# A sparse-attention and mixture-of-experts kernel: row indices on another engine, sums per tile, a fixed table of early places

## Chip, cores, metric

One core of one Trainium2 chip. The metric is the device time of one execution in microseconds (us); three runs of the kernel before gave 916.04, 916.60 and 919.87 us, a median of 916.60.

## What is computed

Attention over 4 batches and 8 heads of 576 tokens with 64 values each. Of each row of 576 scores only the 32 largest are kept. Its output, 512 values per token, goes into a mixture of 8 experts (512 to 1024 to 512), of which each token uses one:

```python
    scores = scale * np.matmul(q, k.transpose(0, 1, 3, 2))
    kth = np.partition(scores, -top_k, axis=-1)[..., -top_k:-top_k + 1]
    mask = scores >= kth
    scores = np.where(mask, scores, -1000000000.0)
...
            if s == 0 or local_gate[b, s] < 0.5:
                e = fresh_e
            else:
                e = prev_e if prev_e >= 0 else fresh_e
...
            h = np.maximum(x[b, s] @ w1[e], 0.0)
            out[b, s] = p[e] * (h @ w2[e])
```

Between the two stand a softmax over the kept scores, its product with v, and the heads laid side by side as x; `fresh_e` is the expert with the largest logit, `p` the softmax of the logits.

## The kernel before

**Tiles, groups, steps.** Attention is cut into 144 tiles of 128 query rows, and three tiles make a group: 48 groups, six for each of the eight values of `r`. A tile's 576 scores are folded into the larger and the smaller of each of 288 pairs. VectorE finds the 32 largest by eights: `best` (MAX8, L1089) and `strike` (MATCH_REPLACE8, L1092), four rounds on the larger halves and two on the smaller ones. At the start of a group it makes the larger halves (`larger_halves`, one TENSOR_TENSOR at L1103) and, right behind them, the threshold `kth` of the group before.

**The step around a threshold.** Each engine's order is written out by hand. In the step of a group with number k within r, GpSimd (`mask`) waits for `kth` and makes `edge` (`edges`, L1536), then `guard_sums`, then `subtract` of tiles 0 and 1 (L1541), then `smaller_halves` of the next group (L1515: sum of both halves less the larger), `subtract` of tile 2, `early_moves`, and `sums` of the group after the next (L1508, one operation over three tiles), then `biases` and `add_logits`. `subtract` waits for ScalarE's `below` (L836), and ScalarE's exponential (L843) for `subtract`. VectorE waits for `smaller_halves` ahead of its last two rounds. TensorE's step is: scores of a tile two groups ahead (L446), values of the group before (L485), scores, early place 0, turn of tile 0 (transposes, L456), scores, `turn_back` (L502), turn of tile 1, early place 1, turn of tile 2. ScalarE copies scores from PSUM (`take`, L828), turned tiles (`take_pT`, L851) and the results of the early parts in the same order.

**Early tiles.** When a batch's attention is done, its routing is found beside the next batch, and up to 64 tokens per expert and batch are put through their expert early: twelve tiles, four after each of the first three batches (rounds b = 0, 1, 2). A tile is cut into "turn" (transposes of gathered rows, L577) and eight portions. Portions 0 and 1 are the first half of the first product (L595), 2 turns the hidden values of that half (L588) and starts the second half, 3 ends it, 4 turns those and starts the second product (L604), 5, 6 and 7 go on with it. Portion 0 needs ScalarE's copy of "turn", 2 its copy of 1, 4 its copy of 3, 6 its copy of 4. Portion 7 ends with the turn of the next tile. `early_parts` spreads the list of portions evenly over the places of a round (24, 24 and 14 places, at two places per step, steps q = 4 to 15, 16 to 27 and 28 to 34), so that up to three fall into one place. Step q belongs to group q + 12. The last tile's portions (`LAST`) lie partly behind the table, among the attention's last steps.

**The indices of the early rows.** TensorE sums them (L547), ScalarE copies them (`take_rows`, L880) in step k = 3, and VectorE makes from them, at (k, rnd) = (4, 1) of its own order, `early_f` (L1335), `early_in` (L1336), `early_out` (L1338) and `early_gate` (L1339). GpSimd waits for them in `early_moves` of step q = 12 b + 3 and then gathers the rows of two tiles by indirect DMA (L1480). Results are scattered likewise (L1486).

After attention come the routing of all other tokens and the experts' main loop (from about 735 us).

## Time and profile before

| | us |
|---|---|
| median of three runs | 916.60 |
| the profiled execution | 917.19 |
| its span in the trace | 915.3 |
| TensorE busy | 758.8 (83%) |
| VectorE busy | 707.3 (77%) |
| GpSimd busy | 519.6 (57%) |
| ScalarE busy | 513.0 (56%) |
| L1089 MAX8, 864 times | 338.8 |
| L1092 MATCH_REPLACE8, 576 times | 249.2 |

In the profile PE is TensorE, DVE is VectorE, ACT is ScalarE, POOL is GpSimd, and PEld is TensorE's weight load. Busy shares are means over stages with different limits: VectorE is busy nine tenths and more of nearly every fortieth of the span up to about 660 us, TensorE from about 250 us on. An idle time is given with the instruction whose end released the engine. A row of a timeline may merge several instructions of one line (x8), and its length then spans them all.

### The profile page before, as it was taken

What the parts mean: (1) busy time and instruction counts of PE and PEld (TensorE: products, weight loads), DVE (VectorE), ACT (ScalarE), POOL (GpSimd) and SP (SyncE); (2) the same over time, 40 slices, a digit from 0 to 9 for tenths busy, and PEclk for the clock granted to TensorE, in tenths of its full rate; (3) what the DMA queues carried; (4) which work ended last, traced back from release to release, by engine and by line L of the source; (5) the groups of instructions that cost most, each with busy time, mean ns of one, the idle gap of its engine ahead of it and who ended that gap; (6) DMA issues with size and microseconds to landing.
All of it is one profiled execution on the core that took longest, in us unless ns stands there. A gap on an engine that the chain in (4) does not pass through costs nothing.

```text
span 915.3 us, 17305 instructions
## 1 busy us (share of the span) xinstructions
PE 758.8 (83%) x4434; PEld 402.7 (44%) x4435; DVE 707.3 (77%) x2393; ACT 513.0 (56%) x1089; POOL 519.6 (57%) x554
## 2 busy tenths in 40 slices
PE   3675767766699989896999998789988799999995
PEld 1343544444354544453444444334444344444442
DVE  6999999999999999999999999988984621010100
ACT  2767677756488777665777776557676211111110
POOL 2766777675668777675876866566765111111110
PEclk7679688787599999988999998989999899999998
DMA  3091101030137565665667676628669644755810
GB/s 131 8 408 46 54 1 54 3 104 15 63 142 294 210 242 214 270 251 204 237 223 303 235 278 255 243 78 322 254 250 360 268 161 171 276 211 216 342 61 25
DMA packets 23466, 171.21 MB, mean 187 GB/s; under 512 B 5259, under 2 KB 6539, under 8 KB 15184
## 3 DMA queue, kind: packets, MB, share of 16 engines
q10 hardware_dynamic: 6624, 96.47, 26.8%
q1 hardware_dynamic: 12912, 62.43, 18.2%
q0 software_dynamic: 3840, 11.28, 3.6%
q8 instruction: 36, 0.59, 0.3%
q14 instruction: 54, 0.44, 0.1%
HBM read 160.73 MB, written 10.75 MB: 187 GB/s over the span
## 4 chain that ended last, share of the span: by engine, by line
PE 37%; DVE 27%; issue 22%; ACT 8%; POOL 2%; DMA 1%; ACTq 1%; DVEq 0%; POOLq 0%
DVE top L1089 14%; DVE pair L1092 9%; PE ps L754 8%; PE ps L759 8%; PE ps L595 4%; PE ps L604 4%; PE ps L456 4%; PE ps L485 3%; ACT p_sb L836 2%; ACT p_sb L843 2%; PE ps L446 2%; ACT pT_sb L851 1%; PE ps L744 1%; DVE pair L1103 1%; PE ps L588 1%
## 5 line engine op out<-in xcount | busy, mean ns | idle before, releaser
L1089 DVE MAX8 top<-pair 128x8 f32<-128x288 f32 x864 | 338.8, 447 | 16.4 <-POOL pair L1515 15.9
L1092 DVE MATCH_REPLACE8 pair<-top,pair 128x288 f32<-128x288 f32 x576 | 249.2, 442 | 0.0
L1541 POOL TENSOR_TENSOR p_sb<-s_sb,p_sb 128x576 f32<-128x576 f32 x143 | 200.3, 1416 | 56.1 <-ACT p_sb L836 56.1
L456 PE MATMUL ps<-id_sb,p_sb 128*128 128x128 f32 x720 | 121.2, 305 | 95.0 <-ACT p_sb L843 94.7
L851 ACT ACTIVATE pT_sb<-ps 128x640 f32<-128x640 f32 x144 | 101.5, 705 | 111.8 <-PE ps L456 110.0
L456 PEld LDWEIGHTS ps<-id_sb,p_sb 128*128 128x128 f32 x720 | 87.6, 156 | 158.6 <-issue 158.3
L836 ACT ACTIVATE p_sb<-s_sb,edge 128x576 f32<-128x576 f32 x143 | 100.3, 765 | 72.5 <-POOL edge L1536 72.4
L446 PE MATMUL ps<-qk_sb 64*128 64x288 f32 (+1 forms) x640 | 120.6, 497 | 6.0 <-DMA qk_sb<-in_qk 4.2
L1422 DVE TENSOR_SCALAR moe<-ps 128x512 f32<-128x512 f32 x22 | 15.2, 692 | 138.6 <-PE ps L754 138.6
L1508 POOL TENSOR_TENSOR pair<-s_sb 128x864 int32<-128x864 int32 x48 | 103.6, 2159 | 32.1 <-ACT s_sb L828 29.4
L485 PE MATMUL ps<-pT_sb,v_sb 128*64 128x64 f32 (+5 forms) x1152 | 104.3, 335 | 12.0 <-ACT pT_sb L851 12.0
L595 PE MATMUL ps<-w_sb,moe 128*64 128x512 f32 x384 | 96.1, 630 | 20.5 <-issue 14.6
L843 ACT ACTIVATE p_sb<-p_sb,nmax 128x576 f32<-128x576 f32 x144 | 110.7, 769 | 1.0 <-POOL p_sb L1541 1.0
L1515 POOL TENSOR_TENSOR pair<-pair 128x864 int32<-128x864 int32 x48 | 100.3, 2090 | 0.3 <-DVE pair L1092 0.3
L828 ACT ACTIVATE s_sb<-ps 128x576 f32<-128x576 f32 x144 | 92.4, 642 | 12.7 <-PE ps L446 11.1
L485 PEld LDWEIGHTS ps<-pT_sb,v_sb 128*64 128x64 f32 x1152 | 71.8, 152 | 56.9 <-issue 45.2
L604 PE MATMUL ps<-w_sb,moe 128*64 128x512 f32 x384 | 92.6, 615 | 0.0
L1600 POOL DMA_INDIRECT out<-moe,now_out x11 | 11.2, 1021 | 134.7 <-ACT moe L1041 134.7
L754 PE MATMUL ps<-w_sb,moe 128*128 x176 | 79.4, 594 | 1.2 <-DVE moe L1416 0.9
L759 PE MATMUL ps<-w_sb,moe 128*128 x176 | 79.2, 592 | 0.0
L1034 ACT ACTIVATE moe<-ps 128x512 f32<-128x512 f32 x22 | 13.1, 597 | 97.6 <-PE ps L744 97.6
L1536 POOL TENSOR_SCALAR edge<-kth 128x3 f32<-128x3 f32 (+1 forms) x48 | 10.9, 228 | 92.2 <-DVE kth L1117 91.5
(155 smaller groups left out, 808.4 us busy)
## 6 DMA issues: line engine op xcount, KB each, us to landing
w_sb<-in_w ACTq DMA_DIRECT2D x46, 2048.0 KB, 10.8
w_sb<-in_w SPq DMA_DIRECT2D x18, 2048.0 KB, 11.4
qk_sb<-in_qk SPq DMA_DIRECT2D x15, 864.0 KB, 4.7
v_sb<-in_v SPq DMA_DIRECT2D x16, 320.0 KB, 4.6
x_dram<-w_sb SPq DMA_DIRECT2D x3, 1024.0 KB, 15.0
qk_sb<-in_qk SPq DMA_DIRECT2D x2, 432.0 KB, 3.7
x_dram<-w_sb SPq DMA_DIRECT2D x1, 768.0 KB, 14.3
x_dram<-w_sb SPq DMA_DIRECT2D x6, 64.0 KB, 14.9
```

The lines of the kernel that those rows point to most:

```text
L446: mm = pe.matmul(ps[o, bank + half, 0:HALF], qk_sb[d, a, two, q], qk_sb[d, a, two, S:S + HALF], start=True, stop=True)
L456: mm = pe.transpose(ps[:, bank + c // 4, (c % 4) * P:(c % 4 + 1) * P], p_at(n % GROUP)[:, c * P:(c + 1) * P], id_sb[:, :])
L485: mm = pe.matmul(ps[D * low:D * low + D, 4, q], v_sb[:, a, two, chunk, :], pT_sb[:, chunk, q], start=c == 0, stop=c == 2)
L595: mm = pe.matmul(ps[o, bank, :], xT_sb[:, t % 2, c, o], w_sb[:, at:at + 512], start=c == 0, stop=c == DC - 1)
L604: mm = pe.matmul(ps[o, 6, :], hT_sb[:, f, o], w_sb[:, at:at + MODEL], start=f == 0, stop=f == FC - 1)
L754: return pe.matmul(ps[:, 1 + half, :], xT_sb[:, par, k, :], w_sb[:, bass.ds(at1 + (k * F + half * 512), 512)], start=k == 0, stop=k == DC - 1)
L759: return pe.matmul(ps[:, 5 + par, :], hT_sb[:, f, :], w_sb[:, bass.ds(at1 + (DC * F + f * MODEL), MODEL)], start=f == 0, stop=f == FC - 1)
L836: act.activation(p_at(j)[:, 0:S], s_at(n % RING), ACT.Relu, bias=edge[:, k % 2, j:j + 1], scale=-STEEP).then_inc(masked, 1)
L843: act.activation(p_at(j)[:, 0:S], p_at(j)[:, 0:S], ACT.Exp, bias=nmax[:, k % 2, j:j + 1], accum_out=psum[:, k % 2, j:j + 1]).then_inc(p_do ...
L1089: dve.max(top_at(g, j, low, rnd), half_at(g, j, low, rnd)).then_inc(chain, 1)
L1092: dve.match_replace(half_at(g, j, low, rnd + 1), top_at(g, j, low, rnd), half_at(g, j, low, rnd), NEG).then_inc(chain, 1)
L1541: pool.tensor_tensor(p_at(j)[:, 0:S], s_at((GROUP * k + j) % RING), p_at(j)[:, 0:S], ALU.subtract).then_inc(added, 1)
```

## The change

- `sums` is called per tile. The sum of tile 0 stands ahead of `subtract(0)`, that of tile 1 ahead of `subtract(2)`, that of tile 2 behind `early_moves`. `smaller_halves` moves ahead of `subtract(1)`.
- The indices are made by GpSimd (`early_rows`, five operations with waits between them) at the start of the `early_moves` of step q = 12 b + 3. The gates are copied by ScalarE in `take_rows`. TensorE no longer waits for the gates before a turn.
- `early_parts` is a table written out: in the first two rounds six places (three steps) per tile, with portions (0, 1), (2), (3), (4), (5, 6), (7); the first tile of a round has its "turn" alone in a place and (2, 3) in one. The third round has a denser table of 14 places. Portion 0 of the last tile moves from place (34, 1) to behind it.

```diff
@@ -188,7 +188,8 @@
         rank_sb = ranked[:, BLOCKS:2 * BLOCKS, :]
-        rows_sb = ranked[:, 2 * BLOCKS + 1, :]
+        rows_sb = ranked[:, 2 * BLOCKS + 1, 0:TER]
+        used_sb = ranked[:, 2 * BLOCKS + 1, TER:2 * TER]
...
@@ -309,15 +310,18 @@
         def early_parts():
+
+            spread = [[(0, 1), (2,), (3,), (4,), (5, 6), (7,)]] * TER
+            first = [("turn",), (0, 1), (2, 3), (4,), (5, 6), (7,)]
+            dense = [[("turn",), (0, 1), (2, 3), (4, 5), (6, 7)], [(0,), (1,), (2, 3), (4, 5), (6, 7)],
+                     [(0, 1), (2, 3), (4, 5, 6), (7,)]]
             table = {}
             for b in range(ROUNDS_E):
-                start, last = 2 * GROUPS * b + FROM, b == ROUNDS_E - 1
-                stop = (STEPS - 1, 0) if last else (2 * GROUPS * (b + 1) + FROM, 0)
-                at = [(q, j) for q in range(start, STEPS) for j in range(SLOTS) if (q, j) < stop]
-                parts = [("turn", TER * b)] + [(c, t) for t in range(TER * b, TER * (b + 1) - last) for c in range(CHUNKS)]
-                for n, part in enumerate(parts):
-                    table.setdefault(at[n * len(at) // len(parts)], []).append(part)
-            table.setdefault((STEPS - 2, SLOTS - 1), []).append((0, LAST))
+                at = SLOTS * (2 * GROUPS * b + FROM)
+                for n, places in enumerate(dense if b == ROUNDS_E - 1 else [first] + spread[1:]):
+                    for part in places:
+                        table[divmod(at, SLOTS)] = [(c, TER * b + n) for c in part]
+                        at += 1
             return table
@@ -571,8 +575,6 @@
                     pe.wait_ge(ehT_done, 2 * t)
-                if t % TER == 0:
-                    pe.wait_ge(early_row_gate, t // TER + 1)
                 for c in range(DC):
@@ -678,7 +680,8 @@
             values(r, k - 1)
-            early_first(LAST, 0, 6, range(2, DC))
+            early_part(0, LAST)
+            early_part(1, LAST)
             turn(r, GROUP * k)
@@ -877,7 +880,8 @@
                 act.wait_ge(early_rows_ps, b + 1)
-                act.activation(rows_sb, ps[:, 3, 0:E], ACT.Copy).then_inc(early_rows_in, 1)
+                act.activation(early_gate[:, b * TER:(b + 1) * TER], ps[:, 3, TER:2 * TER], ACT.Copy)
+                act.activation(rows_sb, ps[:, 3, 0:TER], ACT.Copy).then_inc(early_rows_in, 1)
@@ -917,7 +921,7 @@
                     if t % TER == 0:
-                        act.wait_ge(early_row_gate, t // TER + 1)
+                        act.wait_ge(early_rows_in, t // TER + 1)
                     if t > 1:
@@ -1328,15 +1332,6 @@
                         dve.tensor_copy(left[:, :], left_f[:, :]).then_inc(left_ready, 1)
-                elif (k, rnd) == (4, 1):
-                    t = slice(b * TER, (b + 1) * TER)
-                    rows = rows_sb
-                    dve.wait_ge(early_rows_in, b + 1)
-                    step(dve.tensor_scalar(early_f[:, t], rows[:, 0:TER], float(SKIP), None, ALU.add))
-                    dve.scalar_tensor_tensor(out=early_in[:, t], in0=early_f[:, t], scalar=float(SKIP),
-                                             in1=early_f[:, t], op0=ALU.is_lt, op1=ALU.mult).then_inc(early_row_in, 1)
-                    dve.tensor_copy(early_out[:, t], early_f[:, t]).then_inc(early_row_out, 1)
-                    dve.tensor_copy(early_gate[:, t], rows[:, TER:2 * TER]).then_inc(early_row_gate, 1)
@@ -1474,6 +1469,18 @@
+            def early_rows(b):
+                t = slice(b * TER, (b + 1) * TER)
+                pool.wait_ge(early_rows_in, b + 1)
+                pool.tensor_scalar(early_f[:, t], rows_sb, float(SKIP), None, ALU.add).then_inc(early_found, 1)
+                pool.wait_ge(early_found, 3 * b + 1)
+                pool.tensor_scalar(used_sb, early_f[:, t], float(SKIP), None, ALU.is_lt).then_inc(early_found, 1)
+                pool.tensor_copy(early_out[:, t], early_f[:, t]).then_inc(early_row_out, 1)
+                pool.wait_ge(early_found, 3 * b + 2)
+                pool.tensor_tensor(early_f[:, t], early_f[:, t], used_sb, ALU.mult).then_inc(early_found, 1)
+                pool.wait_ge(early_found, 3 * b + 3)
+                pool.tensor_copy(early_in[:, t], early_f[:, t]).then_inc(early_row_in, 1)
+
             def early_gather(t):
@@ -1490,6 +1497,7 @@
                     if q == 2 * GROUPS * b + FROM - 1:
+                        early_rows(b)
                         pool.wait_ge(early_row_in, b + 1)
@@ -1501,16 +1509,16 @@
-            def sums(g):
-
-                a, b = (x.bitcast(I32) for x in halves_at(g))
-                hold(pool, evac, BIAS + GROUP * (g + 1))
-                pool.tensor_tensor(pair[:, 2 + g % 2, :, :].bitcast(I32), a, b, ALU.add).then_inc(summed, 1)
+            def sums(g, j):
+
+                a, b = (x[:, j, :].bitcast(I32) for x in halves_at(g))
+                hold(pool, evac, BIAS + GROUP * g + j + 1)
+                pool.tensor_tensor(pair[:, 2 + g % 2, j, :].bitcast(I32), a, b, ALU.add).then_inc(summed, 1)
...
                 larger, smaller = (pair[:, at, :, :].bitcast(I32) for at in (0, 2 + g % 2))
-                hold(pool, summed, g + 1)
+                hold(pool, summed, GROUP * (g + 1))
                 hold(pool, upper_done, GROUP * (g + 1))
@@ -1545,14 +1553,20 @@
                         guard_sums(*before(r, k, 1))
+                    more = GROUPS * r + k + 2 < TILES // GROUP
+                    if more:
+                        sums(GROUPS * r + k + 2, 0)
                     subtract(0)
-                    subtract(1)
                     if not final:
                         smaller_halves(GROUPS * r + k + 1)
+                    subtract(1)
+                    if more:
+                        sums(GROUPS * r + k + 2, 1)
+                    if not final:
                         subtract(2)
                     early_moves(GROUPS * (r - 2) + k)
-                    if GROUPS * r + k + 2 < TILES // GROUP:
-                        sums(GROUPS * r + k + 2)
+                    if more:
+                        sums(GROUPS * r + k + 2, 2)
                     if k < GROUPS - 1:
@@ -1560,10 +1574,12 @@
-            sums(0)
+            for j in range(GROUP):
+                sums(0, j)
             smaller_halves(0)
             biases(0, 0)
-            sums(1)
+            for j in range(GROUP):
+                sums(1, j)
             for r in range(UNITS // 2):
...
             guard_sums(UNITS // 2 - 1, GROUPS - 1)
```

## Rows read from the trace of the kernel before

**Rows 1.** The profile's page: busy time by engine, then the chain that ended last by engine.

```profile
PE 758.8 (83%) x4434; PEld 402.7 (44%) x4435; DVE 707.3 (77%) x2393; ACT 513.0 (56%) x1089; POOL 519.6 (57%) x554
...
PE 37%; DVE 27%; issue 22%; ACT 8%; POOL 2%; DMA 1%; ACTq 1%; DVEq 0%; POOLq 0%
```

**Rows 2.** Groups of VectorE instructions by line: busy us, mean ns | idle before, releaser.

```profile
L1103 DVE TENSOR_TENSOR pair<-s_sb 128x864 f32<-128x864 f32 x47 | 58.6, 1247 | 2.5 <-ACT s_sb L828 2.5
...
L1336 DVE SCALAR_TENSOR_TENSOR early_in<-early_f 128x4 int32<-128x4 f32 x3 | 5.8, 1935 | 0.1
...
L1339 DVE COPY early_gate<-ranked 128x4 f32<-128x4 f32 x3 | 4.1, 1378 | 0.0
...
L1335 DVE TENSOR_SCALAR early_f<-ranked 128x4 f32<-128x4 f32 x3 | 2.6, 878 | 2.6 <-ACT ranked L880 2.6
```

**Rows 3.** VectorE in order of time, `larger_halves` only: start us, length us, instruction.

```profile
177.03 1.05 DVE L1103 TENSOR_TENSOR pair<-s_sb 128x864 f32<-128x864 f32 x1
...
190.02 1.04 DVE L1103 TENSOR_TENSOR pair<-s_sb 128x864 f32<-128x864 f32 x1
...
241.29 1.04 DVE L1103 TENSOR_TENSOR pair<-s_sb 128x864 f32<-128x864 f32 x1
...
363.88 1.04 DVE L1103 TENSOR_TENSOR pair<-s_sb 128x864 f32<-128x864 f32 x1
...
603.38 1.06 DVE L1103 TENSOR_TENSOR pair<-s_sb 128x864 f32<-128x864 f32 x1 [0.31 <-ACT s_sb L828]
...
679.58 1.06 DVE L1103 TENSOR_TENSOR pair<-s_sb 128x864 f32<-128x864 f32 x1 [0.66 <-ACT s_sb L828]
```

**Rows 4.** VectorE and GpSimd in order of time, around 229 us.

```profile
229.73 2.01 POOL L1515 TENSOR_TENSOR pair<-pair 128x864 int32<-128x864 int32 x1
...
229.83 1.93 DVE L1336 SCALAR_TENSOR_TENSOR early_in<-early_f 128x4 int32<-128x4 f32 x1
```

**Rows 5.** GpSimd and VectorE in order of time, around 295 us.

```profile
295.01 1.00 POOL L1480 DMA_INDIRECT moe<-x_dram,early_in  x1 [0.30 <-issue]
295.71 3.29 DVE L1103 TENSOR_TENSOR pair<-s_sb 128x864 f32<-128x864 f32 x1
296.04 2.03 POOL L1508 TENSOR_TENSOR pair<-s_sb 128x864 int32<-128x864 int32 x1
```

**Rows 6.** GpSimd by line: min/median/max ns; then groups: busy us, mean ns | idle before.

```profile
L1515 POOL TENSOR_TENSOR pair<-pair x48: 2007/2026/3072, 11.2 to 690.0; 128x864 int32<-128x864 int32 x48
...
L1541 POOL TENSOR_TENSOR p_sb<-s_sb,p_sb x143: 1397/1415/1438, 24.2 to 704.2; 128x576 f32<-128x576 f32 x143
...
L1508 POOL TENSOR_TENSOR pair<-s_sb 128x864 int32<-128x864 int32 x48 | 103.6, 2159 | 32.1 <-ACT s_sb L828 29.4
...
L1536 POOL TENSOR_SCALAR edge<-kth 128x3 f32<-128x3 f32 (+1 forms) x48 | 10.9, 228 | 92.2 <-DVE kth L1117 91.5
```

**Rows 7.** TensorE and ScalarE in order of time, start of the third early round.

```profile
594.89 0.78 ACT L843 ACTIVATE p_sb<-p_sb,nmax 128x576 f32<-128x576 f32 x1
...
596.88 3.57 PE L595 MATMUL ps<-w_sb,moe 128*64 128x512 f32 x8 [7.31 <-issue]
...
606.31 0.66 PE L588 MATMUL ps<-id_sb,moe 128*128 128x128 f32 x4 [0.87 <-ACT moe L906]
...
608.77 0.77 PE L456 MATMUL ps<-id_sb,p_sb 128*128 128x128 f32 x5
```

**Rows 8.** One stretch: busy us (count) of PE, PEld, DVE, ACT, POOL; granted PE clock; DMA.

```profile
590.00:603.40 13.40, 6.33 (x28) 2.95 (x28) 13.09 (x48) 6.36 (x12) 7.65 (x7) 0.75 0.57 241
```

**Rows 9.** VectorE in order of time: its two longest waits for `smaller_halves`.

```profile
616.74 1.18 DVE L1089 MAX8 top<-pair 128x8 f32<-128x288 f32 x3 [3.71 <-POOL pair L1515]
...
692.21 1.54 DVE L1089 MAX8 top<-pair 128x8 f32<-128x288 f32 x4 [7.13 <-POOL pair L1515]
```

**Rows 10.** TensorE in order of time, the last step with early work.

```profile
698.58 1.94 PE L595 MATMUL ps<-w_sb,moe 128*64 128x512 f32 x8 [1.11 <-ACT moe L934]
700.44 0.77 PE L456 MATMUL ps<-id_sb,p_sb 128*128 128x128 f32 x5
```

More of the change, by code:

```diff
@@ L293, in build @@
         early_rows_ps = sem("early_rows_ps")
+        early_found = sem("early_found")
         early_row_in = sem("early_row_in")
         early_row_out = sem("early_row_out")
-        early_row_gate = sem("early_row_gate")
         ew1_in = sem("ew1_in")
```

## The prediction

> **What bounds the kernel now.** I read the page first, for who is busy and whose work lies on the chain that ended last. No engine is busy all the time: TensorE 83%, VectorE 77%, and the chain is 37% TensorE, 27% VectorE [rows 1]. So the bound changes with the stage, and the next view has to be in order of time. The starts of `larger_halves` on VectorE are a clock for that: one per group. Where no early tile runs, two of them lie 190.02 - 177.03 = 12.99 us apart [rows 3], and that is VectorE's own work, without a wait. Every interval above 12.99 us is loss, and it sits in three places.
>
> First, the step where the early rows' indices are made. VectorE's three costly operations there have 4 columns and yet take 1.94, 1.38 and 0.88 us, three times each, and it idles 2.6 us ahead of the first [rows 2]. Rows in order of time say why: `early_in`, begun at 229.83, ends when GpSimd's `smaller_halves` (229.73 + 2.01) does [rows 4].
>
> Second, the steps with early tiles. In the first round the nine intervals from 241.29 to 363.88 are 122.6 us long, 5.7 above nine times 12.99; in the third the five from 603.38 to 679.58 are 76.2 us, 11.2 above five times 12.99 [rows 3]. What I take from this is that the third round is the worst one.
>
> Third, what delays VectorE in that round. It waits for `smaller_halves` 3.71 us at 616.74 and 7.13 us at 692.21 [rows 9]. GpSimd isn't full there; it is behind ScalarE and TensorE. TensorE stood 7.31 us in early place 0 of the round's first step until 596.88, since "turn" and portion 0 share that place, and ScalarE copies "turn" only behind `below` and an exponential [rows 7]. Later it waits in places that hold two dependent portions: five times, 0.87, 0.70, 0.70, 0.87 and 1.11 us (the first in [rows 7], the last in [rows 10]), 4.25 us in all.
>
> **Part 1: indices off VectorE.** Removed are 3 x (1.94 + 1.38 + 0.88) = 12.6 us and 2.6 us of waiting, 15.2 us, all on an engine with no slack in those steps. GpSimd gets five operations of 3 or 4 columns at 0.23 us each [rows 6], and three waits between them at an estimated 0.2 us: about 1.7 us, three times. They stand ahead of two gathers (1.00 us one [rows 5]) and the last sum. What is queued behind them is that sum, `biases` and the next `edge`; who waits is ScalarE's `below`. GpSimd idles about 4.7 us before that `edge` now. VectorE comes to it 5 us earlier, so the cover is nearly used up: the next `larger_halves` now arrives while GpSimd is in its gathers. What that costs no row shows directly. The nearest ones: at 295.71 `larger_halves` came during a gather's last 0.3 us, was passed by GpSimd's sum at 296.04 and took 3.29 us in place of 1.04 [rows 5]. From below: it gets in at once, 0. From above: it is held through both gathers and the last sum, 3.1 us. I take 1.0 us, one gather, since GpSimd stops for some tenths between two gathers and VectorE is waiting by then. Net: 15.2 - 3.0 = 12.2 us; in the third round the chain is not VectorE's but that of `edge`, which gains 1 us less: 11.2 us.
>
> The Trainium skill ("SBUF — State Buffer", Who interferes with whom) says that a VectorE instruction with two SBUF inputs contends with a GpSimd instruction that reads SBUF, not with one that only writes it. A gather writes descriptors, so by this rule `larger_halves` would have gone ahead at 295.71; [rows 5] speak against it, though on 0.3 us of overlap only. By the rule the collision of part 1 costs 0 to 0.8 us; by the row up to 3.1. Its case is rival B, whose time is worked out from rows.
>
> **Part 2: sums per tile.** One operation of 864 columns takes 2.03 us, one of 576 columns 1.42 us [rows 6], so 0.61 us per 288 columns plus 0.2 fixed, 0.8 us for one tile: 2.4 us in place of 2.03 per group, some 0.3 us more of GpSimd. Between ends of 0 and 0.7 us I take 0.3. In quiet steps it is hidden by GpSimd's wait for `kth` (2 us and more); without that cover it would cost 46 x 0.3 = 14 us. The sum of tile 0 runs while `below` of tile 0 does (0.8 us), so it delays `subtract(0)` by nothing. `smaller_halves` comes one subtraction sooner, 1.42 us [rows 6]. It pays only where VectorE waits for it, that is in part 3. In the last group it needs no sum beside it, so all of it comes. In steps with scatter and gather, GpSimd's end stays where it is, so I expect the collisions with `larger_halves` (1.0 to 2.3 us, four in the first two rounds) to stay, at about 1.3 us each, and no gain from the split there.
>
> **Part 3: the timetable.** In the third round's first step, "turn" alone is in place 0. TensorE then goes on with the turn of tile 0 as soon as its exponential ends, 594.89 + 0.78 + 0.2 for the accumulator's read = 595.9, not 596.88, and doesn't do portion 0 first. Its clock is low there (0.75 granted in the stretch [rows 8]: portion 0 took 3.57 us, later ones 1.94 [rows 7, 10]). Counted on: turn 1.3, scores 1.3, `turn_back` 1.5 (these now bear the low clock), turn of tile 1 0.8, portions 0 and 1 3.9, turn of tile 2 0.8: 605.5, where the rows have 608.77 + 0.77 = 609.5 [rows 7]. 4.0 us earlier. From there on TensorE is full (6.9 us of attention and 6.5 to 9 us of early work a step, above 12.99), so what it saves comes through: the waits in dependent places after that, 0.70 + 0.70 + 0.87 + 1.11 = 3.4 us. Against it, the work up to the last turn of step 34 is one portion with its turns fuller (portion 2 in, portion 0 of `LAST` out): 0.6 us. At the turn of 700.44 [rows 10] that is 4.0 + 3.4 - 0.6 = 6.8 us. VectorE follows, since `smaller_halves` needs that same turn: its wait at 692.21 shrinks by about as much. Behind it portion 0 of `LAST`, 1.94 us [rows 10], now stands between the values and the turn of the last group, with nothing beside it: 6.8 - 1.9 = 4.9 us.
>
> In the first round, of the 5.7 us I keep 1.3 us of gain: the first step's stall is gone, but 17.5 us of early work per tile in three steps and three times 6.9 us are 38.2 us of 39.0, so that TensorE stays just behind, and the collisions stay. The second round I take at 1.1 us.
>
> **Sum.** 11.2 + 1.3 + 1.1 + 4.9 = 18.5 us. 917.2 - 18.5 = 898.7 us for the profiled execution, which lies 0.6 us above the median of 916.6; so 898 us.
>
> **Rivals.**
> A, the forecast: 898, with 893 to 904 as its own range (collisions 0.3 to 2 us each). Chance 0.50.
> B, gathers don't hold `larger_halves` up: 3 us of part 1 come back, and of the four collisions some 3 us more: 892. Against it, [rows 5]; for it, that those show 0.3 us of overlap only. Chance 0.14. (The Trainium skill's rule above speaks for it.)
> C, `larger_halves` is held through both gathers and the sum, 3.1 us in place of 1.0 three times (+6.3), and in the four steps with scatter and gather 2.8 in place of 1.3 (+6): 910. For it, the 3.29 us of [rows 5]. Chance 0.16.
> D, the timetable brings nothing, since TensorE is full in those steps whatever the order, and VectorE's waits return one portion later. Only part 1 is left: 917.2 - 11.2 = 906. Against it, the 7.31 us. Chance 0.12.
> E, slower: GpSimd already waits 29.4 us, eleven times, for ScalarE's copies of scores ahead of its sums [rows 6]. Now those waits would stand ahead of `subtract` and `smaller_halves`. If the copies of tiles 0 and 1 are the late ones, all of it goes into the loop kth, `subtract`, exponential, turn: 898.7 + 29.4 = 928. It decides from a copy of tile 1 that ends later than `subtract(1)`. Against it, both engines' order: the copy of tile 0 is ahead of `below`, that of tile 1 ahead of the turn, and the late one is tile 2's, whose sum stays last. Chance 0.08.
>
> The measurement can tell about 0.5%, 4.6 us. A, B and D are faster by more, C in part (910 is 7 us below, 912.0 the border): faster 0.83, same 0.10, slower 0.07. The range takes in A, B, D and C's middle: 890 to 910.5.
>
> **What would show it.** Part 1: no VectorE operation on `early_f`; the interval of that step 5 us shorter, and the length of the `larger_halves` behind it: 1.04 (B), about 2 (A), 4 (C). Part 2: single sums near 0.8 us; VectorE's idle time on `smaller_halves` (15.9 us now) down to half or less. Part 3: no stall of 4.8 to 7.3 us at a round's start, no wait for a copy in early places; the last turn of step 34 some 14 to 16 us earlier than 701.2, part 1's gains among them. If GpSimd idles ahead of sums of tile 0 or 1, E is true. If TensorE's clock falls in places where it was full, the count of part 3 is wrong.

## The result and the profile after

| | before | after |
|---|---|---|
| median of the runs side by side, us | 917.32 | 903.33 (four runs, 902.08 to 905.5) |
| the profiled execution, us | 917.19 | 902.08 |
| its span, us | 915.3 | 900.3 |

The ratio is 0.9849, with a 95% interval of 0.9825 to 0.9872: 1.5% faster. The profiled executions differ by 15.1 us, where the sum of the prediction had 18.5. The page comes first; its rows answer to [rows 1, 2, 6].

```profile
PE 763.5 (85%) x4434; PEld 407.8 (45%) x4435; DVE 688.2 (76%) x2381; ACT 516.1 (57%) x1092; POOL 539.9 (60%) x665
...
PE 43%; DVE 22%; issue 19%; ACT 6%; POOL 5%; DMA 3%; ACTq 1%; DVEq 0%; POOLq 0%
...
L1093 DVE MAX8 top<-pair 128x8 f32<-128x288 f32 x864 | 338.5, 447 | 15.1 <-POOL pair L1523 14.1
...
L1516 POOL TENSOR_TENSOR pair<-s_sb 128x288 int32<-128x288 int32 x144 | 124.2, 863 | 49.1 <-ACT s_sb L831 46.9
```

VectorE lost 19.1 us of work and GpSimd got 20.3. The chain has moved from VectorE to TensorE, and a DMA is now 3% of it. VectorE still waits 14.1 us for `smaller_halves` (L1523), where the prediction wanted the 15.9 us of before halved. The prediction's clock, the starts of `larger_halves`, shows where the 15.1 us come from. First VectorE in the kernel before, three starts that [rows 3] leave out; then the same instruction (L1107) after:

```profile
416.07 1.03 DVE L1103 TENSOR_TENSOR pair<-s_sb 128x864 f32<-128x864 f32 x1
...
538.35 1.04 DVE L1103 TENSOR_TENSOR pair<-s_sb 128x864 f32<-128x864 f32 x1
...
590.01 1.04 DVE L1103 TENSOR_TENSOR pair<-s_sb 128x864 f32<-128x864 f32 x1
```

```profile
236.97 1.04 DVE L1107 TENSOR_TENSOR pair<-s_sb 128x864 f32<-128x864 f32 x1
...
290.34 1.06 DVE L1107 TENSOR_TENSOR pair<-s_sb 128x864 f32<-128x864 f32 x1
...
355.38 1.04 DVE L1107 TENSOR_TENSOR pair<-s_sb 128x864 f32<-128x864 f32 x1
...
403.33 1.04 DVE L1107 TENSOR_TENSOR pair<-s_sb 128x864 f32<-128x864 f32 x1
416.32 1.19 DVE L1107 TENSOR_TENSOR pair<-s_sb 128x864 f32<-128x864 f32 x1
434.20 1.06 DVE L1107 TENSOR_TENSOR pair<-s_sb 128x864 f32<-128x864 f32 x1 [1.26 <-ACT s_sb L831]
...
525.97 1.04 DVE L1107 TENSOR_TENSOR pair<-s_sb 128x864 f32<-128x864 f32 x1
545.12 1.03 DVE L1107 TENSOR_TENSOR pair<-s_sb 128x864 f32<-128x864 f32 x1
...
574.79 1.04 DVE L1107 TENSOR_TENSOR pair<-s_sb 128x864 f32<-128x864 f32 x1
```

With 241.29 and 363.88 of [rows 3], the gain by stage is:

| stage | start before | start after | gain so far | gain in the stage | forecast |
|---|---|---|---|---|---|
| indices of round 1 | 241.29 | 236.97 | 4.3 | 4.3 | 4.1 |
| early work of round 1 | 363.88 | 355.38 | 8.5 | 4.2 | 1.3 |
| routing and indices of round 2 | 416.07 | 403.33 | 12.7 | 4.2 | 4.1 |
| early work of round 2 | 538.35 | 525.97 | 12.4 | -0.4 | 1.1 |
| routing and indices of round 3 | 590.01 | 574.79 | 15.2 | 2.8 | 4.1 |
| third round and all behind it | end | end | 15.1 | -0.1 | 3.9 |

The forecast column has Part 1's 12.2 us in three equal parts, 1.3 and 1.1 for the first two rounds, and 4.9 less the 1.0 for the later `edge` in the last row: 18.5 us. The early work of the first round gave three times what I wrote, that of the second and third nothing.

**What the early rounds lost.** `early_rows` runs on GpSimd from 234.38 to 235.59, 1.2 us where 1.7 was forecast, and the gather starts another 0.64 us behind it. GpSimd in order of time:

```profile
234.38 0.23 POOL L1475 TENSOR_SCALAR early_f<-ranked 128x4 f32<-128x4 f32 x1
...
235.40 0.19 POOL L1482 CAST early_in<-early_f 128x4 int32<-128x4 f32 x1
236.24 1.20 POOL L1487 DMA_INDIRECT moe<-x_dram,early_in  x1 [0.64 <-POOL early_in L1482]
...
289.69 1.07 POOL L1493 DMA_INDIRECT out<-moe,early_out  x1 [0.15 <-issue]
...
403.93 1.28 POOL L1487 DMA_INDIRECT moe<-x_dram,early_in  x1 [0.30 <-issue]
```

`larger_halves` at 236.97 began inside the gather of 236.24 and took 1.04 us; the one at 290.34 began inside the scatter of 289.69 and took 1.06. All of them lie between 1.03 and 1.27 us now, where before seven took 2.0 to 3.3. So neither a gather nor a scatter holds the operation up. The 3.29 us of [rows 5] go with GpSimd's sum: the operation ended at 299.00, 0.93 us behind the end of that sum, little less than the 1.04 us that it takes by itself. That is the rule of the Trainium skill ("SBUF — State Buffer", Who interferes with whom) which the prediction gave to rival B, and the trace agrees.

In rounds 2 and 3 a wait appears that wasn't there. ScalarE issues two weight loads of 2 MB at 402.78 and 403.14, between the two gathers of 402.55 and 403.93. The gathers landed 8.8 and 10.9 us after their issue (median 9.8); in the same place of the kernel before, 5.3. ScalarE's queue, its exponential, and TensorE in order of time:

```profile
402.78 0.34 ACTq L347 DMA_DIRECT2D w_sb<-in_w  x1
...
409.86 0.78 ACT L846 ACTIVATE p_sb<-p_sb,nmax 128x576 f32<-128x576 f32 x1
```

```profile
411.34 1.11 PE L579 MATMUL ps<-id_sb,moe 128*128 128x128 f32 x4 [4.32 <-DMA moe<-x_dram,early_in]
412.25 1.27 PE L460 MATMUL ps<-id_sb,p_sb 128*128 128x128 f32 x5
...
417.26 3.68 PE L597 MATMUL ps<-w_sb,moe 128*64 128x512 f32 x8
...
582.79 1.11 PE L579 MATMUL ps<-id_sb,moe 128*128 128x128 f32 x4 [4.51 <-DMA moe<-x_dram,early_in]
583.70 1.27 PE L460 MATMUL ps<-id_sb,p_sb 128*128 128x128 f32 x5
...
588.72 5.12 PE L597 MATMUL ps<-w_sb,moe 128*64 128x512 f32 x16
...
593.77 0.77 PE L460 MATMUL ps<-id_sb,p_sb 128*128 128x128 f32 x5
```

Most of the 4.32 us would have been idle anyway, since the turn behind it needs the exponential that ends at 410.7. The late gather itself puts the turn off by some 1.4 us, to 412.25. But TensorE has stood still, and what follows is slow: the turn takes 1.27 us (0.77 at 593.77), and portions 0 and 1 together 5.1 to 5.5 us, where two portions at the full clock take 3.65 (the row at 414.81 further down). The windows view says why; its columns are those of [rows 8]:

```profile
406.00:410.00 4.00, 1.02 (x9) 0.30 (x4) 4.00 (x16) 2.62 (x5) 3.58 (x9) 1.00 1.00 424
410.00:415.00 5.00, 3.66 (x15) 2.57 (x15) 5.00 (x21) 3.24 (x8) 5.00 (x4) 0.58 1.02 433
415.00:420.00 5.00, 5.00 (x19) 2.82 (x20) 5.00 (x16) 2.77 (x9) 3.43 (x5) 0.50 0.24 93
420.00:425.00 5.00, 4.80 (x35) 2.13 (x33) 5.00 (x21) 2.03 (x4) 0.69 (x3) 0.89 0.00 2
```

After a stretch in which TensorE was busy 1.02 of 4 us, it was granted 0.58 and then 0.50 of its clock, the level of 1.2 GHz, until its portions were nearly done.

The routing intervals have grown too, from 17.86 to 19.04 us (355.38 to 374.42) and from 17.21 to 19.15 (525.97 to 545.12). VectorE and GpSimd in order of time, first before, then after:

```profile
369.59 2.79 POOL L1541 TENSOR_TENSOR p_sb<-s_sb,p_sb 128x576 f32<-128x576 f32 x2 [0.79 <-ACT p_sb L836]
371.83 1.76 DVE L1306 TENSOR_TENSOR_SCAN placed<-reset,placed 1x576 f32<-1x576 f32 x1 [0.77 <-ACT reset L944]
```

```profile
357.50 0.20 DVE L1266 TENSOR_TENSOR lgs<-lg_all 128x36 f32<-128x36 f32 x1 [1.07 <-POOL lg_all L1469]
...
363.03 2.03 POOL L1523 TENSOR_TENSOR pair<-pair 128x864 int32<-128x864 int32 x1
...
363.85 2.42 DVE L1310 TENSOR_TENSOR_SCAN placed<-reset,placed 1x576 f32<-1x576 f32 x1 [0.77 <-ACT reset L948]
...
429.40 1.18 DVE L1093 MAX8 top<-pair 128x8 f32<-128x288 f32 x3 [3.31 <-POOL pair L1523]
```

Two things are longer. The wait for the logits (`lgs`) is 1.07 us, in the kernel before 0.55; in the next routing interval it is 1.15, before none. And the scan takes 2.42 and 2.46 us in place of 1.76. It ended 1.21 us behind the end of the GpSimd operation that ran when it began, both times: before, that was a `subtract` with 0.55 us to go, now it is `smaller_halves` with 1.21 us to go. Wait and scan together are 1.18 and 1.85 us of the 1.18 and 1.94 us that the two intervals grew.

The last row is what TensorE's lateness makes of VectorE one step later. With the waits of 3.31 us at 429.40 and 2.76 at 600.47, the intervals from 416.32 and 587.77 become 17.88 and 17.49 us long. Below they are called the intervals behind the starts of rounds 2 and 3.

### The profile page after: what moved, and what is told of

The parts are those of the page before. It is cut to its first block, busy times and chain, and to the rows that moved or that the text cites. A ratio compares the mean times of both kernels' runs of the same rounds, so it can differ in the third digit from the quotient of the medians.

```text
span 900.3 us, 17502 instructions
## 1 busy us (share of the span) xinstructions
PE 763.5 (85%) x4434; PEld 407.8 (45%) x4435; DVE 688.2 (76%) x2381; ACT 516.1 (57%) x1092; POOL 539.9 (60%) x665
## 4 chain that ended last, share of the span: by engine, by line
PE 43%; DVE 22%; issue 19%; ACT 6%; POOL 5%; DMA 3%; ACTq 1%; DVEq 0%; POOLq 0%
DVE top L1093 11%; PE ps L757 8%; PE ps L762 8%; DVE pair L1096 7%; PE ps L597 6%; PE ps L606 5%; PE ps L460 5%; PE ps L489 4%; PE ps L450 2%; DMA moe<-x_dram,early_in 2%; ACT p_sb L846 2%; POOL p_sb L1549 2%; ACT pT_sb L854 2%; POOL pair L1523 1%; PE ps L747 1%
## 5 line engine op out<-in xcount | busy, mean ns | idle before, releaser
L1093 DVE MAX8 top<-pair 128x8 f32<-128x288 f32 x864 | 338.5, 447 | 15.1 <-POOL pair L1523 14.1
L1549 POOL TENSOR_TENSOR p_sb<-s_sb,p_sb 128x576 f32<-128x576 f32 x143 | 205.2, 1436 | 4.5 <-ACT p_sb L839 4.5
L1516 POOL TENSOR_TENSOR pair<-s_sb 128x288 int32<-128x288 int32 x144 | 124.2, 863 | 49.1 <-ACT s_sb L831 46.9
L450 PE MATMUL ps<-qk_sb 64*128 64x288 f32 (+1 forms) x640 | 123.0, 506 | 6.2 <-DMA qk_sb<-in_qk 4.2
L846 ACT ACTIVATE p_sb<-p_sb,nmax 128x576 f32<-128x576 f32 x144 | 110.9, 770 | 17.4 <-POOL p_sb L1549 14.9
L1417 DVE TENSOR_SCALAR moe<-ps 128x512 f32<-128x512 f32 x22 | 15.2, 692 | 138.1 <-PE ps L757 138.1
L489 PE MATMUL ps<-pT_sb,v_sb 128*64 128x64 f32 (+5 forms) x1152 | 110.1, 349 | 12.0 <-ACT pT_sb L854 12.0
L489 PEld LDWEIGHTS ps<-pT_sb,v_sb 128*64 128x64 f32 x1152 | 73.9, 158 | 61.6 <-issue 51.5
L1523 POOL TENSOR_TENSOR pair<-pair 128x864 int32<-128x864 int32 x48 | 97.4, 2029 | 0.3 <-POOL pair L1516 0.3
L597 PE MATMUL ps<-w_sb,moe 128*64 128x512 f32 x384 | 92.8, 619 | 0.0
L606 PE MATMUL ps<-w_sb,moe 128*64 128x512 f32 x384 | 91.6, 612 | 0.0
L1616 POOL DMA_INDIRECT out<-moe,now_out x11 | 11.2, 1018 | 133.9 <-ACT moe L1045 133.9
L450 PEld LDWEIGHTS ps<-qk_sb 64*128 64x128 f32 (+1 forms) x640 | 47.6, 196 | 35.7 <-issue 34.8
## 6 DMA issues: line engine op xcount, KB each, us to landing
w_sb<-in_w ACTq DMA_DIRECT2D x46, 2048.0 KB, 10.9
w_sb<-in_w SPq DMA_DIRECT2D x18, 2048.0 KB, 12.7
x_dram<-w_sb SPq DMA_DIRECT2D x6, 64.0 KB, 14.9
```

Source lines behind the costliest of these rows:

```text
L450: mm = pe.matmul(ps[o, bank + half, 0:HALF], qk_sb[d, a, two, q], qk_sb[d, a, two, S:S + HALF], start=True, stop=True)
L489: mm = pe.matmul(ps[D * low:D * low + D, 4, q], v_sb[:, a, two, chunk, :], pT_sb[:, chunk, q], start=c == 0, stop=c == 2)
L597: mm = pe.matmul(ps[o, bank, :], xT_sb[:, t % 2, c, o], w_sb[:, at:at + 512], start=c == 0, stop=c == DC - 1)
L606: mm = pe.matmul(ps[o, 6, :], hT_sb[:, f, o], w_sb[:, at:at + MODEL], start=f == 0, stop=f == FC - 1)
L846: act.activation(p_at(j)[:, 0:S], p_at(j)[:, 0:S], ACT.Exp, bias=nmax[:, k % 2, j:j + 1], accum_out=psum[:, k % 2, j:j + 1]).then_inc(p_do ...
L1093: dve.max(top_at(g, j, low, rnd), half_at(g, j, low, rnd)).then_inc(chain, 1)
```

## The experiments

All but the table alone, which is an edit of the kernel before, are edits of the changed kernel. Each ratio is against the kernel before, run side by side; 0.9849 is the change itself.

**One part undone at a time.** Three kernels, each with one part as it was before: the indices on VectorE, the table, the sums.

```diff
-                        early_rows(b)
...
+                elif (k, rnd) == (4, 1):
+                    step(dve.tensor_scalar(early_f[:, t], rows[:, 0:TER], float(SKIP), None, ALU.add))
```

> The changed kernel, but VectorE makes the early indices and gates again, as in the kernel before. Theory M (part 1 saves VectorE about 15 us, and some 8 us of that were given back, because the gathers of rounds 2 and 3 are now issued just ahead of ScalarE's load of the second weights, so that TensorE waits 4.3 and 4.5 us for them): the 15 us come back, the two waits for gathered rows vanish, about 911 us. Rival N (the waits have nothing to do with when the gathers are issued): 917 to 918 us, with the waits still there.

Measured 0.9927 [0.9899, 0.9956], 908.5 us. The three index intervals are 4.1, 3.4 and 3.4 us longer again, 10.9 us. But the wait for the gathers is gone, and the intervals behind the starts of rounds 2 and 3 are 3.9 and 3.6 us shorter. VectorE:

```profile
425.78 1.04 DVE L1107 TENSOR_TENSOR pair<-s_sb 128x864 f32<-128x864 f32 x1
439.73 1.06 DVE L1107 TENSOR_TENSOR pair<-s_sb 128x864 f32<-128x864 f32 x1 [0.87 <-ACT s_sb L832]
```

13.95 us, where the change has 17.88 (416.32 to 434.20). So of Part 1's gain, some 7.5 us are given back behind the rounds' starts. The low clock alone doesn't bring that loss: here too TensorE idles ahead of the first turn, 4.34 us for the exponential, and is then granted 0.50.

```profile
420.00:425.00 5.00, 5.00 (x19) 2.97 (x20) 5.00 (x21) 3.36 (x8) 4.79 (x5) 0.50 0.41 172
```

But `edge` comes 2.03 us behind `larger_halves` (412.81 to 414.84), where the change has 3.65 (403.33 to 406.98), and no gather is late. With that much less ahead of them, VectorE doesn't wait for `smaller_halves` one step later, slow portions or not.

```diff
-                for n, places in enumerate(dense if b == ROUNDS_E - 1 else [first] + spread[1:]):
+                for n, part in enumerate(parts):
+                    table.setdefault(at[n * len(at) // len(parts)], []).append(part)
```

> The changed kernel with the old early table and the old place of the last tile's portion 0. Theory M: TensorE's stalls at the start of a round and in places with dependent portions come back, and the last group's turn comes 2 us sooner: about 908 us. Rival D of the prediction (the table brings nothing, since TensorE is full anyway, and portion 0 of the last tile behind the table costs 2 us): 901 to 903 us.

Measured 0.9983 [0.9972, 0.9994], 913.9 us: Parts 1 and 2 without Part 3 bring 1.5 us, and both expectations missed. VectorE now waits for ScalarE's scores, which wait for TensorE in the place of "turn" and portion 0. TensorE stood 4.43 us there for the gather, until 414.31. VectorE:

```profile
423.34 1.06 DVE L1103 TENSOR_TENSOR pair<-s_sb 128x864 f32<-128x864 f32 x1 [4.50 <-ACT s_sb L827]
```

```diff
-                    sums(GROUPS * r + k + 2, 0)
...
-                    sums(GROUPS * r + k + 2, 1)
...
-                    sums(GROUPS * r + k + 2, 2)
+                    sums(GROUPS * r + k + 2)
```

> The changed kernel with one sum over three tiles at the step's end and smaller_halves behind subtract(1), as before. Theory M (a 2.03 us operation at the step's end is what held VectorE's larger_halves up; single sums of 0.8 us don't): lengths of 2 to 3.3 us of larger_halves are back in several steps, and smaller_halves comes 1.4 us later where TensorE bounds: about 909 us. Rival (collisions went away since the early places moved, not since the sum was split): 903 to 904.5 us, and larger_halves stays at 1.04 us.

Measured 0.9857 [0.9828, 0.9886], 901.5 us, the same as the change: the split is worth nothing that the times show. The forecast loss of some 6 us didn't come, though its collisions did. Eleven of VectorE's `larger_halves` are long again, 1.99 to 3.28 us, and the routing intervals are back at 17.2 us. Two rows of VectorE:

```profile
263.09 2.34 DVE L1107 TENSOR_TENSOR pair<-s_sb 128x864 f32<-128x864 f32 x1
...
365.30 1.75 DVE L1310 TENSOR_TENSOR_SCAN placed<-reset,placed 1x576 f32<-1x576 f32 x1 [0.77 <-ACT reset L948]
```

**The weights' load behind the gathers.** ScalarE issues the second product's weights of a round's first tile later, behind its copy of "turn", so that they aren't in flight beside the gathers.

```diff
-                    if t < LAST:
+                    if t < LAST and t % TER < TER - 1:
                         for s in range(2):
                             load_w2(act, 2 * ((t + 1) % TER) + s, w2_at(s), ew2_in)
...
+                    if c == "turn" and t > 0:
+                        for s in range(2):
+                            load_w2(act, s, w2_at(s), ew2_in)
```

> The changed kernel, but at the end of rounds 1 and 2 ScalarE loads the next round's first second-weights behind the turn of that round's first tile, not with portion 7 of the last one. Theory M (the gathers' rows share the DMA engines with 4 MB of weights issued 0.2 us behind them): the gathered rows land 5 us after issue, TensorE's two waits of 4.3 and 4.5 us vanish, VectorE's losses behind them (about 4 us each) too: about 896 us. Rival (the gathers themselves are slow or late, whatever else is on the DMA engines): waits and time stay, 903 us; if the weights come too late for portion 4, above 903.

Measured 0.9812 [0.9777, 0.9847], 899.8 us. The interval of the ratio is wide and overlaps that of the change (0.9825 to 0.9872), so the time alone doesn't show a gain. The trace does: the gathers land 3.5 us after their issue, the wait for them is gone, and the intervals behind the starts of rounds 2 and 3 are 15.45 and 16.06 us in place of 17.88 and 17.49. But TensorE now stands before the turn instead, and the slow portions stay. TensorE in order of time, then its clock:

```profile
413.35 1.30 PE L460 MATMUL ps<-id_sb,p_sb 128*128 128x128 f32 x5 [3.52 <-ACT p_sb L846]
...
586.89 5.52 PE L597 MATMUL ps<-w_sb,moe 128*64 128x512 f32 x16
```

```profile
415.00:420.00 5.00, 5.00 (x19) 2.83 (x19) 5.00 (x16) 3.35 (x9) 4.80 (x5) 0.50 0.98 416
```

The wait named by the profile was only part of the price. The low clock followed the idle time here too, though the exponential ended it and not a gather.

The same trace holds a comparison without any edit. In round 1 both kernels issue the same instructions. In the change's trace TensorE idled 1.62 us ahead of the first turn there and kept a granted clock of 1.00; its two portions took 3.65 us, and the interval was 13.68 us. Here it idled 2.77 us, the clock fell to 0.59 from 245 to 250 us, the portions took 5.57 us, and the interval was 16.14.

**Thrown-away matmuls against the low clock.** On top of the late load, seven, then three matmuls against the identity, 512 columns each, behind "turn" of a round's first tile; their result is never read.

```diff
+                    for _ in range(7):
+                        pe.matmul(ps[:, 6, :], id_sb[:, :], wg_sb[:, 0:512], start=True, stop=True)
```

> w2_late, with seven more matmuls (128x128 by 128x512, into the bank that portion 0 will use, results thrown away) behind the turn of each round's first tile, about 3 us in which TensorE idled 2.8 to 3.5 us for the first exponential. Theory K (what is left of the loss at a round's start is TensorE's clock: after that idle time it is granted 1.2 GHz, and portions 0 and 1 take 5.5 us in place of 3.9): portions 0 and 1 take 3.9 us, VectorE's losses of 2.5 to 3 us two intervals behind each round's start go, 893 to 896 us. Rival (TensorE isn't what VectorE waits for there, or the added matmuls push the turn back): 899 to 901 us.

Seven measured 0.9831 [0.9807, 0.9855], 902.6 us: no gain. The clock stays at 1.00 and the portions behind them take some 3.6 us, but the seven take 6.2 us, twice my estimate, and end 2.8 us behind the exponential. TensorE:

```profile
410.54 6.17 PE L616 MATMUL ps<-wg_sb,id_sb 128*128 128x512 f32 x14
```

With three of them, the same edit otherwise (`range(3)`):

> w2_late with three extra matmuls of the kind of w2_warm (0.88 us each there) behind each round's first turn, 2.6 us, so that they end before the first exponential does. Theory K (the low clock of TensorE at the round's start costs VectorE 2.5 to 3 us per round): portions 0 and 1 take 3.9 us, the intervals two behind each round's start lose at most 1.5 us, 894 to 896 us. Rival (the clock there is of no weight, as VectorE is held by the length of the step whatever its first products take): 899 to 900 us.

Three measured 0.9788 [0.9769, 0.9807], 895.4 us. That is clear of the change, but not of the late load alone. TensorE in order of time, its clock, and VectorE:

```profile
414.81 3.65 PE L597 MATMUL ps<-w_sb,moe 128*64 128x512 f32 x16
...
574.60 2.74 PE L616 MATMUL ps<-wg_sb,id_sb 128*128 128x512 f32 x6
```

```profile
415.00:420.00 5.00, 4.84 (x25) 1.69 (x22) 5.00 (x16) 3.41 (x10) 3.95 (x8) 1.00 1.01 428
```

```profile
416.25 1.14 DVE L1114 TENSOR_TENSOR pair<-s_sb 128x864 f32<-128x864 f32 x1
429.88 1.06 DVE L1114 TENSOR_TENSOR pair<-s_sb 128x864 f32<-128x864 f32 x1 [0.46 <-ACT s_sb L835]
```

The clock stays at the level of 2.4 GHz, and the intervals behind the starts of rounds 2 and 3 are both 13.63 us. So the late gather and the low clock share what was lost there: the late load took 2.4 and 1.4 us off the two intervals, the three matmuls another 1.8 and 2.4.

**Who lengthens the routing intervals.** On top of the late load: first the sum of tile 1 put behind `subtract(2)`, then all sums in one as before, then `smaller_halves` behind `subtract(1)` as before, with the sums still split and that of tile 1 behind `subtract(2)`.

```diff
                     subtract(1)
-                    if more:
-                        sums(GROUPS * r + k + 2, 1)
                     if not final:
                         subtract(2)
+                    if more:
+                        sums(GROUPS * r + k + 2, 1)
```

> w2_late, with the sum of tile 1 behind subtract(2) instead of ahead of it. Theory S (sums per tile save VectorE's collisions, but the sum ahead of subtract(2) makes the third exponential and with it the logits later, and VectorE waits for them when it chooses experts; cost 1.9 us in each of the two intervals that hold the routing of batches 2 and 3): those intervals fall from 19.0 and 19.1 us to about 17.5, larger_halves stays at 1.04 to 1.2 us, 896 us. Rival (the routing intervals are longer for another reason): 899 to 900 us, intervals unchanged.

Measured 0.9774 [0.9737, 0.9811], 899.0 us. The intervals are unchanged, 6.06 and 6.15 us above 12.99; the place of this sum isn't their cause.

> w2_late, with the sums and smaller_halves as in the kernel before. Theory S (gains and costs of the split cancel): 898 to 901 us, with larger_halves of 2 us and more in four steps and routing intervals of 17.2 us. Rival (the split is worth 2 us or more once TensorE isn't late): 902 us or more.

Measured 0.9805 [0.9777, 0.9833], 900.8 us (the edit is that of the undone sums, above). Collisions back at 2.0 to 3.3 us, routing intervals back at 17.2: the two cancel, as in the kernel without the late load.

```diff
                     subtract(0)
+                    subtract(1)
                     if not final:
                         smaller_halves(GROUPS * r + k + 1)
-                    subtract(1)
```

> w2_sums_mid, with subtract(1) ahead of smaller_halves again, as in the kernel before; the sums stay per tile. Theory P (the two routing intervals are 1.9 us longer because smaller_halves ahead of subtract(1) makes the second and third exponential, and so the logits, later, and because the scan then meets subtract(1)): those intervals fall from 19.0 and 19.1 us to 17.2 to 17.6, larger_halves stays at 1.04 to 1.3 us, 896 us. Rival (they are longer because of the sum of tile 0 ahead of subtract(0)): intervals unchanged, and where TensorE is late VectorE waits 1.4 us longer for smaller_halves: 900 us or more.

Measured 0.9793 [0.9764, 0.9822], 897.0 us. The first of the two routing intervals runs from 355.37 to 372.62 (17.25 us, against 19.05 with the sum alone moved), the second takes 17.51 against 19.14, VectorE doesn't wait for the logits, and the scan is short. VectorE:

```profile
362.67 1.81 DVE L1313 TENSOR_TENSOR_SCAN placed<-reset,placed 1x576 f32<-1x576 f32 x1 [0.77 <-ACT reset L951]
...
372.62 1.03 DVE L1110 TENSOR_TENSOR pair<-s_sb 128x864 f32<-128x864 f32 x1
```

So it is the place of `smaller_halves`, 2.03 us ahead of `subtract(1)`, that delays the exponentials, the logits and the routing, and that meets the scan. ScalarE's waits say the same: ahead of its exponentials it waited 1.0 us for `subtract` before, 14.9 us in the change, and 1.2 us here. The time alone doesn't show it: its interval overlaps that of the late load alone (0.9812).

**The table by itself.** Two kernels: the table as the only part of the change; and the late load with the table of before.

> The kernel before with the new early table alone. Theory S (the sums are worth nothing net): the same as the table and the sums together, a ratio of 0.992 to 0.994 to the kernel before, 909 us. Rival (the three parts add up, and the split is worth some us beside the table): 911 to 913 us.

Measured 0.9907 [0.9881, 0.9934], 910.3 us, 7.1 us less than the kernel before beside it.

> undo_table with the late load of the second weights, so that the gathers are on time with the old table too. Theory Q (the old table lost so much beside the new place of the indices, ratio 0.998, because portion 0 shares the place of the first turn and ScalarE's copy of it follows a late gather; the two losses of 4.6 and 4.4 us stand there): both of them fall to 1 us or less, 906 us. Rival (the old table loses that much by itself): 911 to 914 us.

Measured 0.993 [0.9911, 0.995], 908.4 us. That misses the forecast of 906 and the rival's 911 to 914. The interval behind the start of round 2 is 1.97 us above 12.99 in place of 4.58, that of round 3 2.69 in place of 4.37, so the late gather was part of what the kernel without the table lost. Ahead of portion 0, in the place that it shares with "turn", TensorE still stands 4.40 us:

```profile
415.80 3.27 PE L594 MATMUL ps<-w_sb,moe 128*64 128x512 f32 x8 [4.40 <-issue]
```

But this place isn't where the table gains with late loads: with the table the two intervals are 2.46 and 3.07 us above 12.99. It gains in the whole of round 2 (405.83 to 526.01, 120.2 us, against 122.3) and of round 3 (574.80 to 662.01, 87.2 us, against 91.9).

Given the indices on GpSimd, the table is worth 1.3% with early loads (0.9983 to 0.9849) and 1.2% with late ones (0.9930 to 0.9812), and 0.9% alone. The intervals of these gains overlap.

**The best of both.** Late loads, three thrown-away matmuls, `smaller_halves` behind `subtract(1)` and the sum of tile 1 behind `subtract(2)`.

> The version with the late w2 loads and three thrown-away matmuls in each first turn, and in addition the sums in the order of the kernel before (sum 1 behind subtract(2) of the tile, the gate's sums last), while they stay split in three. If the two effects add: the routing intervals end at 17.2 to 17.5 us (against 19.0 to 19.2), 1.6 to 1.8 us less twice, VectorE waits 1 to 1.4 us longer for smaller halves only where TensorE is ahead, and the time is 892 to 895 us, a ratio of 0.974 to 0.978. The rival, TensorE bounds the rounds and the waits for the later smaller halves take it back: 895 to 897 us, no better than the version with three matmuls (0.979).

Measured 0.974 [0.9716, 0.9764], 891.8 us: the effects at least add, since the two steps from the late load alone, 0.2% each, would make 0.977. The interval doesn't touch that of the version with three matmuls (0.9769 to 0.9807). By the ratios it is 1.1% faster than the change, and 24 us faster than the kernel before beside it. What it pays is on VectorE, 0.64 and 0.85 us of waiting for the later `smaller_halves` in round 1, and a `larger_halves` held up now and then:

```profile
416.08 1.55 DVE L1114 TENSOR_TENSOR pair<-s_sb 128x864 f32<-128x864 f32 x1
```

## Why the prediction was right and wrong

The sign and the range held; the forecast of 898 was 5.3 us below the median, and the sum of 18.5 us missed by 3.4. That it came so near is in part luck, as terms were wrong both ways. The steps, in their order:

1. **Part 1, 11.2 us.** The three index stages gave 4.3, 4.2 and 2.8 us, 11.4 together where I had 12.2, but out of other terms. What was removed came whole: the intervals with the index operations went from 19.38, 20.12 and 20.24 us to 14.71, 14.71 and 15.10, which is 15.2 us. The 1.0 us for a gather's hold was wrong, the measured hold is 0 (rival B). Instead the other intervals of the same stages lost 3.9 us, 1.2 and 1.9 of them in the routing intervals of rounds 2 and 3, a price of Part 2 that I had nowhere. That the total nearly agrees is chance. The 1.0 us for a later `edge` in the third round is 1.6: `edge` comes 3.64 us behind `larger_halves` (574.79 to 578.43), before 2.04 (590.01 to 592.05), with the gathers and the last sum ahead of it.
2. **Part 1's cover.** I asked what stands behind the five operations on GpSimd, but not what DMA the gathers now meet. They moved 5.5 us ahead (408.1 to 402.6) and met the weight loads; landing took 9.8 us in place of 5.3. The queue that I hadn't looked at was ScalarE's.
3. **Part 2, nothing.** The time is as forecast: 0.9857 without the split, 0.9849 with it. The reason isn't. The collisions that I let stay are all gone (without the split there are eleven), and `smaller_halves` ahead of `subtract(1)` takes about as much back at the routing. Undoing that order (and moving the sum of tile 1, whose place left those intervals as they were) helps where the late load and the matmuls are in: 0.9740 against 0.9788. VectorE's wait for `smaller_halves`, which was to fall from 15.9 us to half, is 14.1: the last wait fell from 7.13 [rows 9] to 5.51 us, but those at 429.40 and 600.47 are new.
4. **Part 3, first round, 1.3 us.** Measured 4.2. The two collisions of that round, of 3.29 [rows 5] and 2.05 us, are gone with Part 2's split, and with them 3.3 us that I had left standing. That stage is 122.6 us long before and 118.4 after; it is 121.5 without the split and 120.7 without the table.
5. **Part 3, third round, 4.0 us at the first step.** This is the step that failed. From the end of the first exponential (582.2) to that of the turn of tile 2 (593.77 + 0.77) the trace has 12.3 us, before 13.6 (595.9 to 609.5), and I had counted 9.6. Missing are 1.5 us, as the turn started at 583.70 behind the late gather, and 1.2 us, as portions 0 and 1 took 5.12 us and not 3.9. The gather's lateness was a term that I had put at nothing, without a look at the weight loads that it meets. The clock's term was mis-sized: I took one slow portion from [rows 7] and the full clock behind it, but TensorE stood idle ahead of its portions as before, and two of them bore the low clock, 0.50 to 0.55 granted from 581 to 591. With the late load and three thrown-away matmuls the same stretch is 8.5 us (578.0 to 586.5), less than my count, so the mechanism, a turn that doesn't wait behind portion 0, was right. The prediction's last sentence named this way to be wrong.
6. **Its tail.** From there to the last turn of step 34 (683.20, before 700.44) 88.7 us in place of 90.9, 2.2 less where I had 3.4 - 0.6 = 2.8: near. Behind that turn the span has 217.1 us left in place of 214.9, 2.2 more where I had 1.9 for portion 0 of `LAST`: right in size, though no run takes this portion's place apart. The last row of the stage table is then -1.6 (`edge`) + 1.3 + 2.2 - 2.2 = -0.3 us, near the table's -0.1. The sign to look for at that turn, 14 to 16 us earlier, didn't follow from my own terms, which add up to 11.2 + 1.3 + 1.1 + 6.8 = 20.4; the trace has 17.2. TensorE, against [rows 10]:

```profile
683.20 0.71 PE L460 MATMUL ps<-id_sb,p_sb 128*128 128x128 f32 x5
```

7. **The second round, 1.1 us.** Measured -0.4, with 3.31 us of waiting at its start that the late gather and the low clock left.
8. **The sum itself.** It added parts as if each were worth the same alone. Without the table the other parts gain 0.2%, not the 1.2% of rival D: VectorE comes earlier and then waits 4.50 us at 423.34 for scores that TensorE has not made. Whether the whole is more than its parts the times hardly show: 0.2% and 0.9% apart, 1.5% together. Rival C's hold didn't occur. Rival E's waits did: GpSimd waits 46.9 us for score copies in place of 29.4, and 29.5 us of that, 23 times, stand ahead of a `subtract(0)`. They add little, since the same copy is ahead of ScalarE's `below`: at 425.11 the sum starts 0.3 us behind `below` and ends at 425.91, some 0.3 us behind where `subtract(0)` could have started. No run takes this cost out alone.

## What to carry to other kernels

When work becomes ready earlier, follow its DMAs too, and ask which transfer of another queue they now meet; then ask what the first engine to wait does to its own clock: here a stretch of idling on TensorE was paid a second time in slow portions. Don't take it that parts of a change add: here two of them gained 0.2% without the third, where 1.2% was forecast. And an order that mixes a gain with a loss (here, a split that frees VectorE and a move that delays the routing) looks worthless until the two are taken apart.

## What the runs showed of the hardware

- A VectorE operation with two inputs ran at its full pace (1.04 and 1.06 us) beside a gather and a scatter that GpSimd issued, but took 2.0 to 3.3 us beside GpSimd's sum over 864 columns. VectorE's scan of 576 columns ended 1.21 us behind the end of the GpSimd operation that ran when it began, whether it took 1.76 us (`subtract`, 0.55 us to go) or 2.42 (`smaller_halves`, 1.21 us to go). GpSimd's operation behind the scan paid too: `subtract` took 2.46 us there in place of 1.42. The scan has two inputs as well, so the rule of the Trainium skill named above ("SBUF — State Buffer", Who interferes with whom) covers both, and the rows agree.
- A gather issued with two 2 MB weight loads landed after 9.8 us, and after 3.5 us with the loads put behind it.
- Three matmuls whose result is thrown away (2.74 us) kept the granted clock at 1.00 where it had been 0.50 to 0.58, and two portions at 3.65 us in place of 5.1 to 5.5. In round 1, with the same instructions, the clock was 1.00 in one execution and 0.59 in another, and the two portions took 3.65 and 5.57 us.
- A 128x512 matmul of the identity took 0.88 us (6.17 us for seven), at a granted clock of 1.00, where I had estimated half.
